# Attention operands, turned rows and rows between the layers placed at multiples of 256 bytes in SBUF

## What was changed

Allocations now take an alignment. Most attention tensors, and the rows and turned rows of the expert layers, begin at a multiple of 256 bytes in each partition, where the default is a multiple of 32; v_s, o_t and i_emb begin at a multiple of 64. The tensors v_s are declared behind maskf. The three tensors stage, whi0 and wlo0, and whi1 and wlo1, are given the alignment too and keep the addresses they had. No instruction, shape, wait or transfer is changed otherwise.

```diff
+LINE = 256
...
-        def sb(name, shape, dt=F32):
-            return ctx.enter_context(nc.sbuf_tensor(name, shape, dt))
+        def sb(name, shape, dt=F32, align=32):
+            return ctx.enter_context(nc.sbuf_tensor(name, shape, dt, align_bytes=align))
...
-        stage = sb("stage", [P, CH, CW])
-        whi0 = sb("whi0", [P, CH, CW], F32R)
-        wlo0 = sb("wlo0", [P, CH, CW], F32R)
+        stage = sb("stage", [P, CH, CW], align=LINE)
+        whi0 = sb("whi0", [P, CH, CW], F32R, align=LINE)
+        wlo0 = sb("wlo0", [P, CH, CW], F32R, align=LINE)
...
-        cum_hl = asb("cum_hl", [HEADS, 2, S], F32R)
-        q_raw = [asb(f"q_raw{a}", [2 * D, S]) for a in range(2)]
-        k_raw = [asb(f"k_raw{a}", [2 * D, S]) for a in range(2)]
-        v_s = [asb(f"v_s{a}", [P, QT, D + 1]) for a in range(3)]
-
-        qA = [asb(f"qA{a}", [2 * D, S], F32R) for a in range(3)]
-        kA = [asb(f"kA{a}", [2 * D, SP_], F32R) for a in range(3)]
-
-        qB = [asb(f"qB{a}", [P, S], F32R) for a in range(3)]
-        kB = [asb(f"kB{a}", [P, SP_], F32R) for a in range(3)]
+        cum_hl = asb("cum_hl", [HEADS, 2, S], F32R, align=LINE)
+        q_raw = [asb(f"q_raw{a}", [2 * D, S], align=LINE) for a in range(2)]
+        k_raw = [asb(f"k_raw{a}", [2 * D, S], align=LINE) for a in range(2)]
+
+        qA = [asb(f"qA{a}", [2 * D, S], F32R, align=LINE) for a in range(3)]
+        kA = [asb(f"kA{a}", [2 * D, SP_], F32R, align=LINE) for a in range(3)]
+
+        qB = [asb(f"qB{a}", [P, S], F32R, align=LINE) for a in range(3)]
+        kB = [asb(f"kB{a}", [P, SP_], F32R, align=LINE) for a in range(3)]
...
-        probT = asb("probT", [P, PT_AT[-1] + LR])
-        maskf = asb("maskf", [P, S])
+        probT = asb("probT", [P, PT_AT[-1] + LR], align=LINE)
+        maskf = asb("maskf", [P, S], align=LINE)
+        v_s = [asb(f"v_s{a}", [P, QT, D + 1], align=LINE // 4) for a in range(3)]
         smin = asb("smin", [P, QT], F32R)
-        o_t = asb("o_t", [D + 1, SP_])
+        o_t = asb("o_t", [D + 1, SP_], align=LINE // 4)
...
-        i_emb = asb("i_emb", [D + 1, H, BW])
+        i_emb = asb("i_emb", [D + 1, H, BW], align=LINE // 4)
...
-        whi1 = sb("whi1", [P, CH, CW], F32R)
-        wlo1 = sb("wlo1", [P, CH, CW], F32R)
+        whi1 = sb("whi1", [P, CH, CW], F32R, align=LINE)
+        wlo1 = sb("wlo1", [P, CH, CW], F32R, align=LINE)
...
-        xg = sb("xg", [P, DM])
-        xT_hi = sb("xT_hi", [P, DM], F32R)
-        xT_lo = sb("xT_lo", [P, DM], F32R)
-        h_s = sb("h_s", [P, FF])
-        hT_hi = sb("hT_hi", [P, FF], F32R)
-        hT_lo = sb("hT_lo", [P, FF], F32R)
-        y_s = sb("y_s", [P, DM])
+        xg = sb("xg", [P, DM], align=LINE)
+        xT_hi = sb("xT_hi", [P, DM], F32R, align=LINE)
+        xT_lo = sb("xT_lo", [P, DM], F32R, align=LINE)
+        h_s = sb("h_s", [P, FF], align=LINE)
+        hT_hi = sb("hT_hi", [P, FF], F32R, align=LINE)
+        hT_lo = sb("hT_lo", [P, FF], F32R, align=LINE)
+        y_s = sb("y_s", [P, DM], align=LINE)
```

More of the change, by code:

```diff
@@ L121, in attention_moe_moe, with asb @@
         least = sb("least", [P, E], I32)
-        stage = sb("stage", [P, CH, CW])
-        whi0 = sb("whi0", [P, CH, CW], F32R)
-        wlo0 = sb("wlo0", [P, CH, CW], F32R)
+        stage = sb("stage", [P, CH, CW], align=LINE)
+        whi0 = sb("whi0", [P, CH, CW], F32R, align=LINE)
+        wlo0 = sb("wlo0", [P, CH, CW], F32R, align=LINE)
         attention = ExitStack()
-        def asb(name, shape, dt=F32):
-            return attention.enter_context(nc.sbuf_tensor(name, shape, dt))
-        cum_hl = asb("cum_hl", [HEADS, 2, S], F32R)
-        q_raw = [asb(f"q_raw{a}", [2 * D, S]) for a in range(2)]
-        k_raw = [asb(f"k_raw{a}", [2 * D, S]) for a in range(2)]
-        v_s = [asb(f"v_s{a}", [P, QT, D + 1]) for a in range(3)]
-        qA = [asb(f"qA{a}", [2 * D, S], F32R) for a in range(3)]
-        kA = [asb(f"kA{a}", [2 * D, SP_], F32R) for a in range(3)]
-        qB = [asb(f"qB{a}", [P, S], F32R) for a in range(3)]
-        kB = [asb(f"kB{a}", [P, SP_], F32R) for a in range(3)]
+        def asb(name, shape, dt=F32, align=32):
+            return attention.enter_context(nc.sbuf_tensor(name, shape, dt, align_bytes=align))
+        cum_hl = asb("cum_hl", [HEADS, 2, S], F32R, align=LINE)
[5 more added lines that the diff above has]
+        kB = [asb(f"kB{a}", [P, SP_], F32R, align=LINE) for a in range(3)]
         CUM, ROW = D, 96
```

## What the kernel has to compute

```python
# batch 4, heads 8, seq 576, head_dim 64: 32 heads, 2304 tokens of width 512
scores = (1 / sqrt(64)) * q @ k.T + (cum[:, None] - cum[None, :])   # cum = cumsum(log f)
scores = where(causal, -1e9, scores)
attn = softmax(scores);  x = concat_heads(attn @ v)                 # 2304 x 512
for layer in (moe, moe2):              # 8 experts, w1 512 x 1024, w2 1024 x 512
    e = argmax(logits(x));  g = softmax(logits(x))[e]
    x = g * (relu(x @ w1[e]) @ w2[e])  # each token through one expert
```

## Baseline

| | |
|---|---|
| time before, median of 3 runs | 907.14 us (904.95 to 907.73) |
| the profiled execution | 906.93 us, span 905.3 us |
| mean granted TensorE clock | 0.984 |
| busy, share of the span | PE 96%, PEld 79%, DVE 63%, ACT 45%, POOL 32% |
| DMA moved | 119.63 MB, mean 132 GB/s |
| chain of waits | PE 81%, DVE 10%, issue 3%, DMA 2%, POOL 1% |

### One profiled run, no edit

The page is one execution under the profiler, slowest core; times in us unless marked ns, Lnnn a source line. Parts: engine busy times, 40 slices in busy tenths (PEclk is TensorE's granted clock), DMA queues, the critical chain, the costliest instruction groups (busy, mean ns, idle before and its releaser), DMA issues.

```text
span 905.3 us, 16398 instructions
## 1 busy us (share of the span) xinstructions
PE 866.2 (96%) x5049; PEld 712.1 (79%) x5050; DVE 574.8 (63%) x1722; ACT 404.8 (45%) x709; POOL 293.6 (32%) x459
## 2 busy tenths in 40 slices
PE   7999999999997999999999999969999999999995
PEld 6788777677777788888888888758888888888884
DVE  7777888888865675748488757426652264426643
ACT  3555655555551552526256535205551254324541
POOL 7444445545444423223223233131122121222120
PEclk9999999999997999999999999979999999999998
DMA  4443443554513754435265534216652162516100
GB/s 143 118 119 112 127 117 114 166 150 119 148 58 101 289 175 143 156 106 186 67 222 177 173 129 160 85 33 215 218 189 93 36 225 68 191 40 220 48 24 24
DMA packets 59244, 119.63 MB, mean 132 GB/s; under 512 B 11934, under 2 KB 20638, under 8 KB 59204
## 3 DMA queue, kind: packets, MB, share of 16 engines
q1 hardware_dynamic: 49620, 96.93, 33.4%
q0 software_dynamic: 9440, 22.18, 7.7%
q10 hardware_dynamic: 144, 0.04, 0.0%
HBM read 104.13 MB, written 17.99 MB: 135 GB/s over the span
## 4 chain that ended last, share of the span: by engine, by line
PE 81%; DVE 10%; issue 3%; DMA 2%; POOL 1%; SPq 1%; ACT 0%; POOLq 0%; DVEq 0%; ACTq 0%
PE ps L639 27%; PE ps L610 26%; PE ps L445 8%; PE ps L432 5%; PE ps L440 4%; DVE ps L871 3%; PE ps L450 2%; PE ps L403 2%; PE ps L481 2%; PE ps L404 1%; PE ps L415 1%; PE ps L416 1%; DVE kA L844 1%; DVE hot L1032 1%; DVE kA L832 1%
## 5 line engine op out<-in xcount | busy, mean ns | idle before, releaser
L1092 DVE TENSOR_TENSOR wlo<-stage,whi 128x1024 fp32r<-128x1024 f32 x136 | 160.0, 1221 | 34.2 <-ACT whi L706 32.7
L706 ACT CAST whi<-stage 128x1024 fp32r<-128x1024 f32 x136 | 133.6, 1054 | 0.0
L773 ACT ACTIVATE h_s<-ps 128x512 f32<-128x512 f32 x44 | 26.4, 599 | 222.4 <-PE ps L610 222.4
L432 PE MATMUL ps<-probT,v_s 128*65 128x448 f32 (+4 forms) x384 | 103.3, 391 | 4.9 <-POOL probT L1302 4.9
L639 PE MATMUL ps<-whi,hT_hi 128*128 128x512 f32 x352 | 99.7, 405 | 0.0
L610 PE MATMUL ps<-whi,xT_hi 128*128 128x512 f32 x352 | 96.3, 396 | 3.0 <-DVE xT_lo L1198 3.0
L639 PE MATMUL ps<-whi,hT_lo 128*128 128x512 f32 x352 | 99.0, 403 | 0.0
L610 PE MATMUL ps<-whi,xT_lo 128*128 128x512 f32 x352 | 96.0, 395 | 0.0
L610 PE MATMUL ps<-wlo,xT_hi 128*128 128x512 f32 x352 | 95.6, 394 | 0.0
L639 PE MATMUL ps<-wlo,hT_hi 128*128 128x512 f32 x352 | 94.8, 391 | 0.0
L871 DVE CUSTOM_DVE_ANT_0 ps<-ps,maskf 128x576 f32<-128x576 f32 (+4 forms) x160 | 75.1, 510 | 17.4 <-PE ps L404 16.1
(11 more groups left out here) (224 smaller groups left out, 1628.7 us busy)
## 6 DMA issues: line engine op xcount, KB each, us to landing
stage<-in_moe_w SPq DMA_DIRECT2D x128, 512.0 KB, 4.4
q_raw<-in_q SPq DMA_DIRECT2D x64, 144.0 KB, 3.9
k_raw<-in_k SPq DMA_DIRECT2D x64, 144.0 KB, 3.1
v_s<-in_v SPq DMA_DIRECT2D x32, 162.5 KB, 2.3
x<-o_rows SPq DMA_DIRECT2D x8, 512.0 KB
kB<-cum_hl SPq DMA_DIRECT2D x64, 2.2 KB, 1.7
table<-entry POOLq DMA_INDIRECT x44, 2.8
table<-tinit SPq DMA_DIRECT2D x2, 288.0 KB
```

The lines of the kernel that those rows point to most:

```text
L432: mm = pe.matmul(ps[0:D + 1, OT_AT + lo:OT_AT + hi], v_s[h % 3][:, t, :], probT[:, col:col + hi - lo], start=(t == 0), stop=(t == QT - 1 o ...
L706: act.copy(whi[b][:, c, :], stage[:, c, :]).then_inc(w_hi[c], 1)
L773: act.activation(h_s[:, 0:512], h_ps[0], ACT.Relu).then_inc(h_relu[0], 1)
L1092: dve.tensor_tensor(wlo[b][:, c, :], stage[:, c, :], whi[b][:, c, :].bitcast(F32), ALU.subtract).then_inc(w_lo[c], 1)
```

## On the chip

Run time stayed within half a per cent, down by 0.39%.

The changed kernel takes 903.05 us in the median of 20 runs (900.86 to 906.42), the kernel before 907.15 us beside it: the ratio is 0.9961, with a 95% interval of 0.9949 to 0.9974. It is faster by 0.39%, some 3.5 us.

The account below looks back on a forecast made before the run. The prediction took TensorE to bound the kernel nearly everywhere the change acts. Its terms summed to 0 to 2.4 us less, of which it took 1 us: 906.1 us, with a range of 898 to 909.5 us.

Parts of the forecast that it names:

- within 0.3%: Whole kernel: the outcome that the time changes by no more than 0.3% either way; chance 0.52.
- TensorE bounds the expert layers: Expert layers: TensorE sets the time; four 512-column matmuls start 0.91 us after the four before them.
- The small terms: Transfers and stores: under 0.5 us less; aligned rows for VectorE, ScalarE and GpSimd: 1% of VectorE's 90 us, 0.9 us.
- The chance of more collisions between VectorE and GpSimd in attention: Attention: new places make accesses collide more often, lengthening VectorE's steps by some per cent, ending at 911 us; slower 0.15.
- the matmuls' term: Expert layers: gain from the stationary operand's place over 2112 matmuls; 32 us if all 15 ns, counted as 0 to 1 us.
- a fixed cost between matmuls: Expert layers and attention: the 15 to 20 ns a matmul above the pure columns is fixed, not one of addresses.
- way to the faster side: Expert layers: a quarter of the matmuls' 15 to 20 ns is an address cost, giving 899 us; faster by over 0.3%: 0.33.

## Looking back

### Why the prediction was right in its range and short on its size

The prediction said 906.1 us, 1 us less than before, with 898 to 909.5 as its range and "within 0.3%" as the likeliest case. The kernel took 903.05 us in the median, 0.39% less (ratio 0.9961, 0.9949 to 0.9974). The range held; the gain was three to four times the forecast. The likeliest case missed by the median, though the interval reaches 0.26%.

**The main cause.** In the expert layers, whose time is set by TensorE's stream of 512-column matmuls, the turned rows (xT_hi, xT_lo, hT_hi, hT_lo, the stationary operand) lay 192 bytes past a multiple of 256 and the weights (the moving operand) at a multiple. Now both lie at a multiple. The step from one matmul to the next fell from 229.2 to 226.7 ns in an undisturbed stretch, by 1.6 ns in the mean over all of them, and a tile of 128 tokens in the second layer from 12.435 to 12.342 us. 2112 such matmuls make 3.4 us. With these four tensors aligned alone the kernel took 902.99 us against 906.45 (ratio 0.9958); with these four alone put back into the changed kernel it took 906.12 us (ratio 0.9995).

**Not the multiple of 256, but the two operands' distance modulo 256.** With the turned rows and the weights both 192 bytes past a multiple, the kernel was fast too: 904.33 us against 907.10, ratio 0.9979, steps of 226.7 ns in the first product. With the turned rows at multiples and the weights 192 bytes past one, it was slower than before: 913.57 us, ratio 1.0066, 233.3 ns a step. Distances of 256 and of 0 modulo 512 were equally quick (226.7 ns), and 64 was slower than 192, so the period that fits is 256 and not 512 or 128. The time with both at 192 fell by 2.8 us only, less than the 3.5 us of both at a multiple; the steps are the same, and the rest is open. That the two reads get in each other's way in SBUF is the reading that fits; no run shows the mechanism itself.

The Trainium skill, page "SBUF — State Buffer", section "Who interferes with whom", gives TensorE two independent read ports, one for the moving operand and one for the loads of the stationary one, and says that TensorE never waits on anyone. The steps of 226.7, 229 and 233.3 ns for the same matmuls at different distances do not fit two reads without effect on one another, and here the measurement decides.

**What held.**
- TensorE bounds the expert layers, so that each ns of a matmul's step reaches the end: 3.4 us from the steps and 3.7 us from the tiles, against some 3.5 us in the ratio.
- Most of what lies above the pure columns is not one of addresses. At the full clock 512 columns are 213 ns; of the 15 to 16 ns above them before, 13.4 remained at the best place tried.
- The small terms (transfers, and VectorE's, ScalarE's and GpSimd's accesses) gave nothing that the traces show. ScalarE's copy of q took 676 ns before and 675 after; TensorE's wait for gathered rows went from 3.2 to 5.1 us, not down; with all of them aligned and only the turned rows put back, the ratio was 0.9995 (0.9979 to 1.001, so that a gain of up to 1.9 us is not excluded by the times alone). The chance of more collisions between VectorE and GpSimd in attention did not come true either: from 22 to 268 us VectorE was busy for 198.8 us before and 199.2 after, and the same heads are done.

**The step that failed.** The prediction put the matmuls' term at 0 to 1 us, since the gap above the columns was about 15 to 20 ns in the expert layers and in attention alike, "whether the moving operand is one that the change moves or not", and so "a fixed cost between matmuls". That comparison could not show an address cost between the operands: in attention qA, kA, qB and kB all lay 96 bytes past a multiple of 256, so that the tensors' distance there was already 0 modulo 256, before as after (the second half of a 288-column pair starts 128 bytes further, in both kernels). In the expert layers it was 192. Two gaps that look alike in rows that resolve 10 ns hid 2.5 ns in 229, and the expert layers have 2112 such matmuls. The 3.4 us that this term measured are what the forecast lacked. Its own way to the faster side, a quarter of the 15 ns as an address cost, named the right mechanism; the size was a tenth (1.6 ns) instead.

Attention's alignment gave nothing. For the score matmuls that fits, as q's and k's tensors kept their distance. But there is a case that does not follow the rule of the expert layers: in the product of probT (moving) with v_s (stationary) the distance went from between 160 and 240 to between 0 and 144 modulo 256, and the step stayed at 269 ns for 320 columns and 391 ns for 448. These operands are fp32, those of the expert layers fp32r. Whether that is the reason no run shows; the effect is shown for the expert layers' matmuls alone.

### What to carry to other kernels

Where a long stream of fp32r matmuls like these sets the time, try the stationary and the moving operand at the same residue modulo 256. The common multiple is one way; with only the turned rows at a multiple and the weights 192 bytes past one, the kernel was 0.7% slower than before (233.3 against 229.3 ns a step). Other matmuls need their own measurement: those of probT with v_s did not change. Such an effect is 1% of one instruction and is not seen in a single duration: take the distance between the same events many tiles apart, or a run of starts, and compare the granted clock before comparing two spans. Before two stages are compared as "with" and "without" a condition, work out the addresses of both operands in each.

### What the runs showed of the hardware

- The step between 512-column fp32r matmuls, each with a new stationary operand, was 226.7, 229 or 233.3 ns by the operands' distance modulo 256 of 0, 192 or 64. At 192 it went 226, 229, 232 ns in turn.
- The fp32 matmuls of probT with v_s kept their steps (269 ns for 320 columns, 391 ns for 448) when the distance of their operands changed.
- Which operand lies further on counts: the same two residues, 0 and 192, cost 229.3 ns with the stationary operand at 192 and 233.3 ns with the moving one there.
- The Trainium skill's page "TensorE: Matmul & The Clock Gate", section "Back-to-back issue gap", puts the isolated gap at N / 2.4 + 2.5 ns, an estimate of 216 ns for 512 columns, and the sustained step at some 131 ns. The best steady step here was 226.7 ns; both figures are below it.
- In a kernel with mixed distances the same pair stepped otherwise than in one with a single distance: the pair 192 with 0 took 232.3 ns against 229, the pair 0 with 0 230.3 ns against 226.7. That the neighbouring groups are the reason is a reading that no run isolates.
